# Extra identity transposes on TensorE at the start of a fused attention and mixture-of-experts kernel

**Profiler page.** One profiled execution on the slowest core, in us unless ns is written; L12 is line 12 of the kernel. 1 busy time (PEld: TensorE's weight loads), 2 busy tenths in 40 slices (PEclk: granted clock), 3 DMA queues, 4 the chain that ended last, 5 costly groups with the idle time before them and its releaser, 6 DMA issues.

```text
span 802.8 us, 16286 instructions
## 1 busy us (share of the span) xinstructions
PE 742.8 (93%) x6031; PEld 701.5 (87%) x6032; DVE 434.2 (54%) x1106; ACT 278.3 (35%) x557; POOL 143.2 (18%) x130
## 2 busy tenths in 40 slices
PE   4999999769999999999997999999999999999990
PEld 3899899669999999999996899989999999999990
DVE  4455766876685765941048545545464646463410
ACT  2555655111222213212242334353434344434220
POOL 3000000010220302302002023232322212222213
PEclk9999999669999999999999899999999999999996
DMA  9950000245163460648661154545454546331312
GB/s 223 260 199 27 29 28 28 86 163 215 37 235 126 141 230 28 235 175 314 220 194 56 61 174 104 168 113 173 110 163 108 170 101 168 107 68 36 41 42 38
DMA packets 49272, 104.19 MB, mean 130 GB/s; under 512 B 19952, under 2 KB 22000, under 8 KB 49216
## 3 DMA queue, kind: packets, MB, share of 16 engines
q1 hardware_dynamic: 40096, 79.98, 30.2%
q0 software_dynamic: 9120, 23.45, 12.1%
HBM read 87.64 MB, written 16.30 MB: 129 GB/s over the span
## 4 chain that ended last, share of the span: by engine, by line
PE 85%; DVE 6%; issue 2%; DMA 2%; ACT 1%; DVEq 1%; POOL 1%; POOLq 0%; SPq 0%; ACTq 0%
PE PS L885 12%; PE PS L887 12%; PE PS L886 12%; PE PS L774 11%; PE PS L786 8%; PE PS L590 5%; PE PS L553 4%; PE PS L570 3%; DVE LISTED L1383 3%; PE PS L933 2%; PE PS L722 2%; PE PS L966 2%; PE PS L494 2%; PE PS L798 2%; PE PS L748 1%
## 5 line engine op out<-in xcount | busy, mean ns | idle before, releaser
L774 PE MATMUL PS<-XTm,W 128*128 128x192 f32 x512 | 98.1, 340 | 1.4 <-ACT XTm L1057 0.7
L885 PE MATMUL PS<-XH,WS_A 128*128 128x416 f32 x256 | 91.8, 358 | 3.6 <-issue 2.0
L885 PE MATMUL PS<-HH,WS_A 128*128 128x416 f32 x256 | 91.4, 357 | 0.0
L786 PE MATMUL PS<-HTm,W 128*128 128x192 f32 x512 | 89.7, 330 | 1.4 <-issue 1.4
L887 PE MATMUL PS<-XH,WS_A 128*128 128x416 f32 x256 | 90.9, 355 | 0.0
L887 PE MATMUL PS<-HH,WS_B 128*128 128x416 f32 x256 | 90.2, 352 | 0.0
L886 PE MATMUL PS<-XL,WS_A 128*128 128x416 f32 x256 | 90.1, 352 | 0.0
L886 PE MATMUL PS<-HL,WS_A 128*128 128x416 f32 x256 | 89.5, 350 | 0.0
L774 PEld LDWEIGHTS PS<-XTm,W 128*128 128x128 f32 x512 | 84.2, 194 | 2.1 <-issue 1.9
L786 PEld LDWEIGHTS PS<-HTm,W 128*128 128x128 f32 x512 | 82.5, 190 | 2.3 <-issue 2.2
L1508 DVE TENSOR_TENSOR WS_B<-W,WS_A 128x1024 fp32r<-128x1024 f32 x32 | 39.2, 1226 | 63.6 <-ACT WS_A L1082 63.6
(11 more groups left out here) (270 smaller groups left out, 1351.3 us busy)
## 6 DMA issues: line engine op xcount, KB each, us to landing
W<-in_moe_w SPq DMA_DIRECT2D x16, 2048.0 KB, 10.3
W<-in_moe_w SPq DMA_DIRECT2D x64, 512.0 KB, 3.6
routed_rows<-X SPq DMA_DIRECT2D x12, 260.0 KB, 2.0
arena<-in_v SPq DMA_DIRECT2D x12, 256.0 KB, 5.8
out<-ZERO POOLq DMA_DIRECT2D x1, 3072.0 KB, 11.9
arena<-in_q SPq DMA_DIRECT2D x2, 1024.0 KB, 7.9
arena<-in_k SPq DMA_DIRECT2D x2, 1024.0 KB, 8.7
arena<-in_q SPq DMA_DIRECT2D x2, 512.0 KB, 5.0
```

The lines of the kernel that those rows point to most:

```text
L774: ins = pe.matmul(bank(2 + f % 2, CAP), W[:, k % 2, f // 2, col], XTm[:, c, :], start=(c == 0), stop=(c == KD - 1))
L786: ins = pe.matmul(bank(4 + d % 2, CAP), W[:, k % 2, 4 + d, f * P:(f + 1) * P], HTm[:, f, :], start=(f == 0), stop=(f == KF - 1))
L885: pe.matmul(acc, w_high, high, start=first, stop=False)
```

**Starting point.**

| | before |
|---|---|
| median of 3 runs (lowest to highest) | 812.14 us (806.63 to 819.22) |
| profiled execution: its own time, its span | 804.5 us, 802.8 us |
| PE busy, share of the span | 742.8 us, 93% |
| DVE busy | 434.2 us, 54% |
| ACT busy | 278.3 us, 35% |
| POOL busy | 143.2 us, 18% |
| PE share of the chain that ended last | 85% |
| mean granted TensorE clock | 0.967 |

**Task.**

```
scores = q @ k.T / sqrt(64); keep = is_sink | (0 <= rel < window)
a = softmax(where(keep, scores, -1e9)); x = a @ v        # (1536, 512) over both batches
x = moe(x):   assigned by sorted logits, 192 tokens an expert;  relu(x @ w1[e]) @ w2[e]
x = moe2(x):  noisy_logits = x @ w_gate + log1p(exp(x @ w_noise)) * noise; top 2 experts
              out[mask] += top2_w * (relu(x[mask] @ w1[e]) @ w2[e])
```

**Change tried.** PE waits for 6 of the 16 constants, then transposes the identity 12 times into bank 5, and only then waits for the rest. After the scores of unit 0 it transposes the identity 8 times into bank 5 before the scores of unit 1. The helper moves to the top of the PE program and takes a bank number. The later calls are kept.

```diff
         @block.tensor
         def _(pe):
+            def keep_awake(n, b=0):
+                for _ in range(n):
+                    pe.transpose(PS[:, b, 0:P], ident[:], ident[:])
+
+            pe.wait_ge(sm["const"], 6)
+            keep_awake(12, 5)
             pe.wait_ge(sm["const"], NCONST)
...
                 for i in range(UNITS + 7):
+                    if i == 1:
+                        keep_awake(8, 5)
                     if i < UNITS:
                         scores(i)
...
-            def keep_awake(n):
-                for _ in range(n):
-                    pe.transpose(PS[:, 0, 0:P], ident[:], ident[:])
 
             keep_awake(56)
```

**After the run.** Slower: a run takes 1.4% more time than it did.

| | before | after |
|---|---|---|
| median (lowest to highest), 5 executions each | 812.14 us (806.63 to 823.29) | 822.59 us (814.12 to 824.65) |
| profiled execution: its own time, its span | 804.5 us, 802.8 us | 823.05 us, 821.4 us |
| PE busy, share of the span | 742.8 us, 93% | 766.6 us, 93% |
| DVE, ACT, POOL busy | 434.2, 278.3, 143.2 us | 433.6, 278.2, 143.1 us |
| PE share of the chain that ended last | 85% | 86% |

The ratio is 1.0135, with a 95% interval of 1.0091 to 1.0178: slower, but within 2%. The ratio leaves out executions more than 1.5% above the fastest of the same kernel; in this program that takes out part of the very spread that the rest of this document is about, so the single times are given as well. For the changed kernel they were 823.05, 819.24, 814.12, 822.59 and 824.65 us.

The account below looks back on a forecast made before the run. The chain to 11.76 us was VectorE's masks, then to 27.28 almost TensorE alone at near half speed; of at most 7.5 us, seven turns saving 0.4 to 0.5 us each gave 3 us, hence 809 us, between 802 and 816.

Parts of the forecast that it names:

- That the rate would rise at 10 to 13 us: TensorE at the start of attention: half speed gives way to full at about 10 to 13 us, before at about 26.
- Twelve transposes at 0.31 us, 3.7 us in all: TensorE between identity (5.51 us) and first keys (9.45): twelve transposes take about 3.7 us and fit into the idle time.
- Eight transposes after the first unit, 1.2 or 2.5 us, mostly hidden: After unit 0's scores: eight transposes cost 2.5 us at the slow rate, 1.2 at the fast, mostly in the mask wait.
- A gain of 3 us, by turns of 2.0 instead of 2.5 us: Attention loop: seven turns each fall from 2.5 to 2.0 us or so, saving 3 us that should reach the end.
- The other side, "the rate does not rise early", at 813 us: Attention start: slow transposes end near 12.8, unit 1 comes about 1 us late, 813 us; no chance of its own given.

**Why the prediction was wrong.**

The prediction said 809 us, within 802 to 816; measured were 822.59 us, 1.35% slower (1.0091 to 1.0178). The main cause is TensorE's clock. In the changed kernel's first profile (823.05 us, close to the median; the other four executions have no trace) the same matmuls ran at half rate until 51.6 us, where the profile before has the full rate from 26.2 us on. That put the end of attention off by 11.9 us, from 142.5 to 154.4, and three stretches of 6.8 us at half clock in the first expert layer, where the profile before had one of 3.4, made it 18.7 us at the end. The added transposes themselves cost 0.2 to 0.6 us: the turn that begins at 16.34 us without the eight begins at 16.50 to 16.96 us in the three profiles of the changed kernel.

**That the rate would rise at 10 to 13 us** is the step that failed. It expected that the added transposes make PE dense enough for the rate to rise at once. In the three executions of the changed kernel that were profiled, the rate rose at 51.6, 31.3 and 51.6 us, never early, although PE was busy almost without a break from 13 us on. All three ran the same instructions: in the third, with the rise at 51.6 us, attention's last matmul came 9.7 us later than in the second with 31.3, and the span was 9.4 us longer (816.8 to 807.4). So the rise is not fixed by the program, and this difference in it is worth about 9.5 us. The late rise recurs: the two at 51.6 us lie within 0.01 us of each other. Three of the changed kernel's 23 executions took 797.06 to 798.27 us, less than any of the 57 of the kernel before; that the rate rose early in them is likely but not shown, since none of the three was profiled. The kernel before spreads as widely, from 799.74 to 828.64 us, but its two profiled executions rose at 26.2 and 25.1 us, so that its spread comes from the rise is not shown.

**That the 1.35% is a property of the change** does not hold. Two more comparisons of the same two kernels gave 0.9841 (0.9769 to 0.9914) and 0.9952 (0.9899 to 1.0006). Over all executions the changed kernel's median is 810.91 us (23 executions, 797.06 to 824.65), the kernel before's 810.90 us (57 executions, 799.74 to 828.64). Both ends of the spread hold a larger share of the changed kernel's executions, 6 of 23 under 805 us against 5 of 57, and 10 of 23 over 815 against 17 of 57, but so few executions do not tell this from chance. Why all five of the first comparison came out high is not settled; no run shows what sets the moment of the rise. That the chip alone sets the times is excluded, since twelve executions of the changed kernel on one chip spread from 801.32 to 823.42; that the chip or the load of the program shifts the odds is not. Nor is it excluded that the added transposes make a late rise more likely: all three rises of the changed kernel are later than the two seen of the kernel before, 26.2 and 25.1 us.

**Twelve transposes at 0.31 us, 3.7 us in all.** The price was taken from two transposes in the chain, whose 0.62 us hold the whole 0.42 us of the second; in a row one starts every 0.21 us. Twelve in a row took 2.82 us, so they ended at 8.4 us and left PE idle for 0.70 us before the first scores. This mis-sized term hid the idle gap. With 16 transposes, which end at 8.9 us, leave 0.21 us and delay nothing, the full rate came at 8.5 us, six executions took 796.45 to 800.59 us, and the ratio was 0.9853 (0.9802 to 0.9904). With 32, without any gap, it came at 10.9 us and six executions took 798.4 to 805.87 us, no better than the 797.06 to 809.12 us of six executions with 12 beside them. So the narrow band is shown for the 16, against 12 on the same chip that spread over 22 us; whether it comes from the longer burst or from the smaller gap was not separated.

**Eight transposes after the first unit, 1.2 or 2.5 us, mostly hidden.** They took 1.97 us at half rate and 1.09 at full rate, and were mostly hidden, as said. They may be of use too: with the 12 alone, the rate in the profiled execution rose at 9.1 us, fell back at 12.5 after PE had been idle for 2.15 us, and rose again at 26.1. That the eight prevent such a fall is not shown, since none of the three profiles with 12 and 8 has an early rise.

**A gain of 3 us, by turns of 2.0 instead of 2.5 us,** was right in its mechanism and too small. Where the rate did rise early, with 16 transposes, a turn took 1.42 us, attention's last matmul came 5.7 us earlier than in the profile before (136.8 to 142.5), and the span was 6.1 us shorter (796.7 to 802.8). VectorE's masks held the loop up less than I had assumed.

**The other side, "the rate does not rise early", at 813 us,** was the right rival with a wrong price. It counted only the eight transposes, 1 us, and took the rise near 26 us for granted as the worst case. One instance of the rise was read as a constant of the kernel; a rise at 51.6 us costs 11.9 us more by the end of attention. The range of 802 to 816 was drawn from three times of the kernel before and had the same fault: more executions of that kernel reach from 799.74 to 828.64 us.

The Trainium skill, "TensorE: Matmul & The Clock Gate", section "What's actually happening", says that the check of PE's activity runs freely and does not start over with the kernel. Two executions of the same instructions with their rises 20.3 us apart agree with that. The same section puts the variation of the rise at about half a microsecond either way; here 20.3 us were measured, and the measurement decides.

**What to carry to other kernels.**

A burst that is to raise TensorE's clock may do so in some executions only. Here 12 transposes that left a gap before the real work spread over 22 us on one chip, and 16 that nearly closed it lay within 4.1 us there. So price such a burst by transposes in a row (12 in 2.82 us here), see in the timeline where it ends, and lengthen it until the spread of the times shrinks, not only until one profile looks right. Where a profile shows the clock rising late, do not take that instant for a constant; ask what else it could be in another execution, and price a change of 1% only with enough executions, since an interval from five of each here excluded the ratios that the next two comparisons measured. Compare spreads and not only medians: the best variant here, with 16, is the one whose times no longer spread.

**What the runs showed of the hardware that was not expected.**

PE was at half rate from 13 to 51.6 us while its records show it busy almost throughout (13.38 of 13.50 us, then 26.00 of 26.00):

```profile
12.50:26.00 13.50, 13.38 (x56) 9.23 (x54) 7.20 (x39) 6.36 (x17) 0.00 (x0) 1.00 1.15 272
26.00:52.00 26.00, 26.00 (x130) 23.96 (x128) 6.95 (x33) 8.21 (x19) 1.27 (x1) 1.00 0.91 271
```

This is the changed kernel's first profile, in windows. So here a busy share of 100% over 26 us went with the half rate, and did not foretell the rise. The granted clock of 1.00 in these windows is not a measurement either, since the trace's first record lies at 51.6 us: the first 26 us after 26.00 hold 130 matmuls here, where the kernel before, at full rate, has 235 in the same window.

The half rate also comes back for 3.4 or 6.8 us at a time in the first expert layer, not always at the same places: at 367.5 us in the first profile of the kernel before, at 236.8 and 369.9 in its second, at 249.6, 317.9 and 386.1 in the changed kernel's first, at 239.5 and 372.6 in its second, at 249.6 and 382.7 in its third, at 367.5 with the 12 alone, and nowhere there in the profiles with 16 or 32 transposes. Whether that follows from the earlier start of these two or from chance was not tried.
